# Block sums in quarters, outputs staged in spent x, later low parts, and wider attention spacing in a fused attention and two-FFN kernel

## The edit

- `sum_blocks`: each of the four differences is made in four quarters. For the first pair they start only once all x of the first layer has been split; for the later pairs each quarter waits for a product of its own, two products apart. `T_COUNT` follows.
- POOL's low parts of weights are cut into one instruction for each 512 or 256 columns.
- The outputs are copied from PSUM to the part of xT whose blocks are dead, not to a stage of three slots; the wait of a copy for an earlier store of its slot falls away, and a new wait stands before the first copy of a pair.
- At the two pair changes `split_block_lo` (DVE) stands two products behind `split_block_hi` (ACT) and not in the same one; the high parts move too.
- In tiles 0 to 2 the attention bursts are spread over all products of a tile and not up to eight products before its end.

```diff
-        over = len(products) - 2 * sums - begin
+        over = len(products) - begin
...
-            out_stage = keep("out_stage", [P, TS, DM], side="right")
...
-            x_last = keep("x_last", [P, FC * DM - 8 * TOK - TS * DM], F32R, side="right")
+            x_last = keep("x_last", [P, FC * DM - 8 * TOK], F32R, side="right")
...
-            T_COUNT = {5: 1, 3: 2, 2: 3, 6: 4}
+            T_COUNT = {5: TG, 3: 2 * TG, 2: 3 * TG, 6: 4 * TG}
...
-                    act.wait_ge(t_done, 4 * t + T_COUNT[p])
+                    act.wait_ge(t_done, 4 * TG * t + T_COUNT[p])
...
+            def out_stage(t, n):
+                at = xT[:, 2 * t * TG:2 * (t + 1) * TG, :, :].rearrange("p w k q -> p (w k q)")
+                return at[:, n * DM:(n + 1) * DM]
+
             def copy_out(act, t, n):
-                bank, done = OUT_ORDER[n], 2 * TS * t + n
+                bank = OUT_ORDER[n]
+                if n == 0:
+                    act.wait_ge(xop_split, NPR * (t + 1))
...
-                if done >= TS:
-                    act.wait_ge(out_stored[n % TS], 16 * (done // TS))
-                act.activation(out_stage[:, n % TS, :], ps[:, bank, 0:DM], ACT.Copy).then_inc(out_copied, 1)
+                act.activation(out_stage(t, n), ps[:, bank, 0:DM], ACT.Copy).then_inc(out_copied, 1)
...
-            SPLITS_BEHIND = {1: 0, 2: 1, 3: 2, 4: 3}
-            LATE_SPLITS = {0: 4, 1: 5, 2: 6}
+            HI_BEHIND, LATE_HI = {0: 0, 1: 1, 2: 2, 3: 3, 5: 4, 6: 5}, {0: 6}
+            LO_BEHIND, LATE_LO = {2: 0, 3: 1, 4: 2, 5: 3}, {0: 4, 1: 5, 3: 6}
...
-                        for t, block_p in splits_behind(J, p):
+                        for t, block_p in splits_behind(J, p, HI_BEHIND, LATE_HI):
                             split_block_hi(act, t, block_p)
...
-                        for t, block_p in splits_behind(J, p):
+                        for t, block_p in splits_behind(J, p, LO_BEHIND, LATE_LO):
                             split_block_lo(dve, t, block_p)
...
-                    for first, until in ((0, 2), (2, 4), (4, 5)):
-                        last = gp.tensor_tensor(parts[:, 2 + first:2 + until, 1, :],
...
+                    for n in range(5):
+                        last = gp.tensor_tensor(parts[:, 2 + n, 1, :], w_sums[:, n, :, :].rearrange("p k f -> p (k f)"),
+                                                parts[:, 2 + n, 0, :].bitcast(F32), ALU.subtract)
...
                     if t:
                         gp.wait_ge(xop_split, NPR * t)
+                    else:
+                        gp.wait_ge(x_split, TILES * KC)
                     for n, (to, left, right) in enumerate([(t3, b22, b12), (b12, b12, b11), (t2, b22, b12), (t4, t2, b21)]):
-                        if n:
-                            gp.wait_ge(t_done, 4 * t + n)
-                        gp.tensor_tensor(to, left, right, ALU.subtract).then_inc(t_done, 1)
+                        for g in range(TG):
+                            if t:
+                                gp.wait_ge(p_done, NPR * (HC * (t - 1) + 1) + 2 * (TG * n + g) + 1)
+                            if n:
+                                gp.wait_ge(t_done, 4 * TG * t + TG * (n - 1) + g + 1)
+                            gp.tensor_tensor(to[:, g, :, :], left[:, g, :, :], right[:, g, :, :],
+                                             ALU.subtract).then_inc(t_done, 1)
...
-                    gp.tensor_tensor(w_out_lo[:, c, :], w2_stage[:, c % 2, :], w_hi[:, 1, c, :].bitcast(F32),
-                                     ALU.subtract).then_inc(w2_split, 1)
+                    for cols in (slice(0, DM // 2), slice(DM // 2, DM)):
+                        last = gp.tensor_tensor(w_out_lo[:, c, cols], w2_stage[:, c % 2, cols],
+                                                w_hi[:, 1, c, cols].bitcast(F32), ALU.subtract)
+                    last.then_inc(w2_split, 1)
```

More of the change, by code:

```diff
@@ L213, in attention_then_two_ffns @@
         out_done, out_copied = sem("out_done"), sem("out_copied")
-        out_stored = [sem(f"out_stored{slot}") for slot in range(TS)]
+        out_stored = sem("out_stored")
         raw_loaded = [sem(f"raw_loaded{slot}") for slot in range(2)]
@@ L903, in store_out, with splits_behind @@
                 sp.wait_ge(out_copied, 2 * TS * t + n + 1)
-                sp.dma_start(out[row:row + P, :], out_stage[:, n % TS, :]).then_inc(out_stored[n % TS], 16)
+                sp.dma_start(out[row:row + P, :], out_stage(t, n)).then_inc(out_stored, 16)
             BEHIND = [1, 2, 1, 2, 2, 2, 2]
             COPIES_BEHIND = {5: [0, 1], 6: [2, 3]}
-            SPLITS_BEHIND = {1: 0, 2: 1, 3: 2, 4: 3}
-            LATE_SPLITS = {0: 4, 1: 5, 2: 6}
[L914 to L919, removed]
+            HI_BEHIND, LATE_HI = {0: 0, 1: 1, 2: 2, 3: 3, 5: 4, 6: 5}, {0: 6}
+            LO_BEHIND, LATE_LO = {2: 0, 3: 1, 4: 2, 5: 3}, {0: 4, 1: 5, 3: 6}
+            def splits_behind(J, p, behind, late):
+                if J % HC == HC - 1 and J + 1 < LAST_J and p in behind:
+                    return [(J // HC + 1, behind[p])]
+                if J and J % HC == 0 and p in late:
+                    return [(J // HC, late[p])]
                 return []
@@ L1026, in _ @@
                     store_out(sp, TILE_PAIRS - 1, n)
-                for slot in range(TS):
-                    sp.wait_ge(out_stored[slot], 16 * 2 * TILE_PAIRS)
+                sp.wait_ge(out_stored, 16 * 2 * TS * TILE_PAIRS)
             @block.tensor
@@ L1340, in _ @@
                     gp.wait_ge(raw_hi_done, j + 1)
-                    gp.tensor_tensor(parts[:, 0:2, 1, :], raw[:, j % 2, 0, :, :].rearrange("p (n k) f -> p n (k f)", n=2),
-                                     parts[:, 0:2, 0, :].bitcast(F32), ALU.subtract).then_inc(raw_lo_done, 1)
+                    for n in range(2):
+                        last = gp.tensor_tensor(parts[:, n, 1, :],
+                                                raw[:, j % 2, 0, HK * n:HK * (n + 1), :].rearrange("p k f -> p (k f)"),
+                                                parts[:, n, 0, :].bitcast(F32), ALU.subtract)
+                    last.then_inc(raw_lo_done, 1)
                     gp.wait_ge(sum_hi_done, j + 1)
-                    for first, until in ((0, 2), (2, 4), (4, 5)):
-                        last = gp.tensor_tensor(parts[:, 2 + first:2 + until, 1, :],
-                                                w_sums[:, first:until, :, :].rearrange("p n k f -> p n (k f)"),
-                                                parts[:, 2 + first:2 + until, 0, :].bitcast(F32), ALU.subtract)
+                    for n in range(5):
+                        last = gp.tensor_tensor(parts[:, 2 + n, 1, :], w_sums[:, n, :, :].rearrange("p k f -> p (k f)"),
+                                                parts[:, 2 + n, 0, :].bitcast(F32), ALU.subtract)
                     last.then_inc(sum_lo_done, 1)
```

## What the kernel has to compute

```python
# q, k, v: (4, 8, 576, 64) float32; factor = 4
q_d, k_d, v_d = means over groups of 4 positions
out_up    = repeat(softmax_attention(q_d, k_d, v_d), 4)      # coarse attention
out_local = softmax_attention(q, k, v, mask=|i - j| < 4)      # local attention
x = (out_up + out_local) as (2304, 512)
h = x @ w_in;   x = (max(h, 0) + alpha * min(h, 0)) @ w_out            # 512 -> 2048 -> 512
h = x @ w2_in;  out = where(h > 0, h, exp(min(h, 0)) - 1) @ w2_out     # 512 -> 2048 -> 512
```

## Baseline

| what | before |
|---|---|
| time, median of 3 runs | 967.51 us (967.45 to 968.24) |
| the profiled execution's own time | 968.92 us |
| its span | 967.1 us |
| PE busy | 940.8 us (97%) |
| PEld busy | 883.5 us (91%) |
| DVE busy | 576.2 us (60%) |
| ACT busy | 328.9 us (34%) |
| POOL busy | 272.2 us (28%) |
| PE's waits for DVE, L885 (low part of a unit) | 4.1 us in all, 2 times, longest 3.3 |
| PE's waits for DVE, L857 into h_parts | 4.0 us, 4 times |
| PE's waits for DVE, L293 (low part of x, first layer) | 3.6 us, 3 times |
| PE's waits for DVE, L315 (low part of g) | 2.0 us, 4 times |

### Its profile

The page is one execution under the profiler, slowest core; times in us unless marked ns, Lnnn a source line. Parts: engine busy times, 40 slices in busy tenths (PEclk is TensorE's granted clock), DMA queues, the critical chain, the costliest instruction groups (busy, mean ns, idle before and its releaser), DMA issues.

```text
span 967.1 us, 15216 instructions
## 1 busy us (share of the span) xinstructions
PE 940.8 (97%) x5620; PEld 883.5 (91%) x5620; DVE 576.2 (60%) x1100; ACT 328.9 (34%) x756; POOL 272.2 (28%) x319
## 2 busy tenths in 40 slices
PE   8999999999999999999989999999989999999998
PEld 6999999999999999999989998888878888788887
DVE  6875666565655545454465576656666566756563
ACT  6853334333433222232222132323433233423233
POOL 3898942222210324454545552000030000000000
PEclk9999999999999999999999999999999999999999
DMA  7665522222211123353452243344444443353411
GB/s 165 166 154 144 140 50 52 51 52 51 52 25 27 28 58 120 100 172 121 159 187 86 65 124 110 109 121 115 114 150 113 120 115 115 122 161 117 118 50 66
DMA packets 119833, 100.69 MB, mean 104 GB/s; under 512 B 66000, under 2 KB 82384, under 8 KB 119760
## 3 DMA queue, kind: packets, MB, share of 16 engines
q1 hardware_dynamic: 118576, 99.42, 36.0%
q10 hardware_dynamic: 1184, 0.30, 0.2%
HBM read 80.29 MB, written 19.40 MB: 103 GB/s over the span
## 4 chain that ended last, share of the span: by engine, by line
PE 80%; DVE 7%; POOL 5%; issue 4%; ACT 3%; DMA 1%; DVEq 0%; SPq 0%; ACTq 0%; POOLq 0%
PE ps L236 24%; PE ps L238 23%; PE ps L237 23%; PE ps L469 3%; PE ps L436 2%; DVE common L885 1%; PE ps L461 1%; DVE h_units L857 1%; DVE act_g L866 1%; POOL w_out_lo L718 1%; POOL w_in_lo L718 1%; PE ps L418 1%; DVE common L293 1%; DVE h_units L874 1%; ACT act_g L870 1%
## 5 line engine op out<-in xcount | busy, mean ns | idle before, releaser
L238 PE MATMUL ps<-common,w_hi 128*128 128x384 f32 x768 | 258.8, 337 | 0.0
L237 PE MATMUL ps<-common,w_hi 128*128 128x384 f32 x768 | 258.5, 337 | 0.0
L237 PEld LDWEIGHTS ps<-common,w_hi 128*128 128x128 f32 x768 | 145.1, 189 | 0.0
L238 PEld LDWEIGHTS ps<-common,w_hi 128*128 128x128 f32 x768 | 144.7, 188 | 0.0
L311 ACT ACTIVATE common<-act_g 128x384 fp32r<-128x384 f32 x96 | 50.4, 525 | 269.6 <-DVE act_g L303 141.3
L236 PE MATMUL ps<-common,w_in_lo 128*128 128x384 f32 x384 | 133.7, 348 | 3.6 <-DVE common L293 3.6
L236 PE MATMUL ps<-common,w_out_lo 128*128 128x384 f32 x384 | 132.8, 346 | 2.0 <-DVE common L315 2.0
L236 PE MATMUL ps<-w_hi,common 128*128 128x512 f32 x288 | 114.1, 396 | 5.1 <-DVE common L885 4.1
L870 ACT ACTIVATE act_g<-act_g 128x384 f32<-128x384 f32 x96 | 50.5, 526 | 197.3 <-DVE act_g L866 197.3
L237 PE MATMUL ps<-w_out_lo,common 128*128 128x512 f32 x288 | 113.8, 395 | 0.0
L238 PE MATMUL ps<-w_hi,common 128*128 128x512 f32 x288 | 113.8, 395 | 0.0
(11 more groups left out here) (103 smaller groups left out, 1616.0 us busy)
## 6 DMA issues: line engine op xcount, KB each, us to landing
ring<-w_in_parts SPq DMA_DIRECT2D x168, 256.0 KB, 2.7
w_in_parts<-parts SPq DMA_DIRECT2D x8, 1280.0 KB, 5.7
qk_nat<-in_q SPq DMA_DIRECT2D x32, 144.0 KB, 2.9
v_nat<-in_v SPq DMA_DIRECT2D x16, 288.0 KB
out<-out_stage SPq DMA_DIRECT2D x18, 256.0 KB, 2.2
qk_nat<-in_k SPq DMA_DIRECT2D x30, 144.0 KB, 3.1
v_blk<-in_v SPq DMA_DIRECT2D x64, 67.5 KB
xT<-in_moe_w_in SPq DMA_DIRECT2D x16, 256.0 KB, 2.8
```

Of the source, the lines that this page charges most:

```text
L237: pe.matmul(psum, l_hi, r_lo, start=False, stop=False)
L238: return pe.matmul(psum, l_hi, r_hi, start=False, stop=stop)
```

## On the chip

Run time went down by 2.2%.

The changed kernel takes 946.33 us (median; 945.83 to 946.88), the kernel before, on the same chip, 967.48 us (967.17 to 968.24). The ratio is 0.978, 95% interval 0.9763 to 0.9797.

What follows compares the result with a forecast made beforehand. TensorE, busy 940.8 of 967.1 us, was taken to set the time. Terms 4 + 2 + 3 + 3 + 0.6 = 12.6 us, cut to 11, gave 967.5 - 11 = 956.5 us, range 951.5 to 961.5.

Steps and rivals of the forecast that it cites:

- The loss was counted rightly: Matmuls counted against undisturbed pace: about 5.5 us lost at 490 to 505, 7.6 at 676 to 715, 3.4 at 811 to 846.
- the sums at the change to the last tile: 490 to 505 us: POOL's block sums hold DVE's lows of x; moving and quartering them returns 4 us.
- the sums at the first pair change: 676 to 715 us: the third pair's block sums are one of two causes of loss; 3 us expected back.
- VectorE's order: Both pair changes: DVE stands in order behind ScalarE's high part; 1.5 us expected back at each.
- The further 1.6 us taken off: Whole kernel: the 12.6 us sum cut to 11, since delays on DVE may partly reappear at the next wait.
- The start of the second layer: Near 580 us: spacing the second pair's sums and halving the w_out lows returns 2 us.
- The attention bursts: Spreading them changes only the spacing of work, DVE and TensorE keep all of it; given zero.
- The tail: End of kernel: the fifth copy no longer waits 2.06 us for a store; TensorE's end then binds, 0.6 us won.
- The way to the other side: Late burst and lows hold products 4 to 6 at both crossings, 2 us at six places, ending at 970; slower 0.03.
- The mechanism of the sums: 490 to 505 us: four lows of x took 8.44 us on DVE, each seeming to wait out one 2.08 us POOL sum.

## Afterwards

### Why the prediction was wrong

The direction was right, the size was half: 11 us forecast, 21.2 us measured. The main cause of the measured gain is that POOL's sums of x blocks no longer hold up VectorE while TensorE depends on it. With these sums alone put back the kernel took 958.92 instead of 946.33 us, and with them alone changed in the kernel before it took 955.06 instead of 967.76 us: 12.6 and 12.7 us, well over half of the gain. The rest is the order of the low parts at the pair changes (5.7 us undone, 5.95 us alone), the spacing of the attention bursts (1.8 us) and the output stage (0.7 us).

Point by point:

- *The loss was counted rightly.* Counting matmuls at the pace of an undisturbed stretch, the prediction found 5.5 us lost at the change to the last tile, 7.6 us at the first pair change and 3.4 us at the second. The changed kernel won 5.8, 7.85 and 2.9 us there.
- *The step that failed: the share of the loss that was taken as won.* For these three places it booked 4, 4.5 and 1.5 us, 10 us of the 16.5 us it had counted. No row gave a reason for the discount. With the causes that it named gone the stretches ran at about the undisturbed pace: the 55 matmuls of 15.0 us took 9.2 us. By its terms: the sums at the change to the last tile, booked at 4 us, cost 7.3 us when put back in the changed kernel and gave 5.8 us alone in the kernel before; the sums at the first pair change, booked at 3 us, cost 4.2 and gave 4.9; VectorE's order, booked at 1.5 us at each pair change, cost 2.9 at each and gave 3.6 and 3.0.
- *The further 1.6 us taken off*, because delays on VectorE might come back at the next wait, had no row either, and they did not come back: between the five places behind the attention at which time was won (the change to the last tile, the start of the second layer, the two pair changes and the tail) the two kernels keep step to a few hundredths of a microsecond.
- *The clock was a part of what was left out, and not all of it.* At the change to the last tile the granted clock was 0.89, that is half speed, 1.2 GHz, for 3.4 us from the last of TensorE's three gaps on; at the first pair change this happened again, behind a gap of 3.6 us. The prediction had the 0.89 before it and did not price it. With the sums put back the clock was at half for 6.8 us at the change to the last tile; with 18 more matmuls in the gaps it stayed at 2.4 GHz there, the stretch took 42.17 instead of 44.76 us, and the kernel 957.11 instead of 958.92 us. The changed kernel has no such fall before its end. The Trainium skill, "TensorE: Matmul & The Clock Gate", Terms, prices throttled time at one minus the granted ratio, by which 6.8 us at half speed would cost 3.4 us, an estimate; the trace shows 2.6 us. A likely reason, not shown, is that TensorE was waiting anyway in a part of that time. At the second pair change the clock did not fall (1.00 over the stretch), and there too only 1.5 of 2.9 us had been booked.
- *The start of the second layer*, 2 us expected, gave 1.85, in part by luck. The prediction took the 4.1 us of waits for a unit's low part (L885) as lying near 580 us. The trace has them at the two pair changes, 3.3 us near 713 us and 0.8 us near 845 us; near 585 us TensorE waited 1.3 us for h_parts (L857). The sums of the second pair did run from 578 to 586 us, and VectorE took 4.3 us for two low parts beside them, so the cause was right. But the prediction also gave a part of the gain to the halved low parts of weights, and with those alone undone the kernel took 945.69 us, no slower.
- *The attention bursts were given zero*, with the reason that both engines keep all their work. That reason was wrong: the end of a tile has a chain of 2.4 us over VectorE and ScalarE behind its last product and about 2.1 us of TensorE work to cover it, and with a burst moved there the wait is gone. The table of before had the sign, 2.0 us of waits for g's low part, of which 1.5 us lay at the ends of the three tiles. With the spacing alone put back the kernel took 948.08 us, and those waits were 1.4 us longer than in the changed kernel.
- *The tail*, 0.6 us, was right: 0.7.
- *The way to the other side*, a last burst close to the tile change and lows two products late that hold up the products, did not occur. The burst near the tile change was a gain (above). VectorE's 13.9 us of standing behind ScalarE went to zero, and with the lows moved back beside the highs the kernel took 953.43 us.

The mechanism of the sums was right. "As if each waited out one POOL operation" is what the runs show: the four low parts took 8.5 us beside four whole sums of 2.0 to 2.2 us, 3.6 us beside quarters, 1.96 us with nothing beside them. The Trainium skill, "SBUF — State Buffer", Terms, says that VectorE and GpSimd share a port pair that one of them holds for a full instruction. The trace agrees for operations with two inputs in SBUF (a low part of g went from 0.56 to 1.68 us beside a whole sum).

Left open: how the 2.9 us won in the first three tiles divide beyond the bursts (1.8 us by the times, 1.4 us by the traces). Of the rest, 0.9 us is one wait of TensorE for POOL in the first tile, 1.7 us before and 0.7 after. In kernels with the same instructions there it differs by as much as 1.2 us, and they reach the end of the three tiles up to 2.1 us apart, so that this rest may be chance.

### What to carry to other kernels

When a stretch runs slower than its own undisturbed pace, and every cause that the trace names is removed, book the whole loss, the slow clock behind the gaps with it; a discount needs a row of its own. Look up where a wait lies before a cause is given to it: a total over the whole span does not say. Work of POOL on SBUF is not free because POOL is idle: cut it short or put it where VectorE has slack (either was nearly enough here), and keep its long operations away from the few VectorE operations on which TensorE waits. Where one engine consumes what another has just produced, put the consumer some products behind the producer in its own order, and leave some independent work for the end of a tile.

### What the hardware showed

- POOL and VectorE took turns, one instruction each, with whole blocks and with quarters: four of VectorE's low parts, 1.96 us with nothing beside them, took 8.5 us beside four of POOL's 2.0 us sums and 3.6 us beside four quarters. POOL lost little with whole blocks, 1.85 us alone and 2.0 to 2.2 us beside VectorE, and more with quarters, 0.60 us alone and 0.92 us beside it.
- VectorE operations with an input in PSUM and at most one in SBUF were not held at all: 0.56 us (L303) and 0.60 us (L300) in the middle of POOL's work. One with a single input in SBUF and its output there was held: L866 takes 0.36 us alone, and beside a sum of the first pair change (kernel before, timeline)

```profile
706.94 1.42 DVE L866 TENSOR_SCALAR act_g<-h_units 128x384 f32<-128x384 f32 x1
```

- Cutting POOL's operations costs it some time: with nothing beside them four quarters took 2.27 us, a whole block 1.85 us. POOL's busy time rose by 13 us, with no effect on the end that the times show.
- Almost the same row of gaps (three, with 1.3 to 1.6 us from one matmul's start to the next) was followed by 3.4 us at half clock in one kernel and by 6.8 us in another. A single gap of 3.4 to 3.6 us was followed by 3.4 us at half clock in each of four kernels; single gaps of up to 2.0 us with full work around them were followed by none.
